# Where GpSimd makes the low part of g, where w_out's rows are split, and whether ScalarE copies level 5 before or after it writes g's high part

**Trace summary.** One profiled execution on the slowest core, in us unless ns is written; L12 is line 12 of the kernel. 1 busy time (PEld: TensorE's weight loads), 2 busy tenths in 40 slices (PEclk: granted clock), 3 DMA queues, 4 the chain that ended last, 5 costly groups with the idle time before them and its releaser, 6 DMA issues.

```text
span 1374.7 us, 26477 instructions
## 1 busy us (share of the span) xinstructions
PE 1333.7 (97%) x10837; PEld 1238.2 (90%) x10837; DVE 885.4 (64%) x1354; ACT 568.5 (41%) x975; POOL 625.3 (45%) x721
## 2 busy tenths in 40 slices
PE   7799899999999999999999999999999999999999
PEld 6788899999999999998999999999999999999998
DVE  7785757575757575466666666666666666666666
ACT  5564444444444444453333323333223444333341
POOL 8677666464656666456212212121212644444330
PEclk9999999999999999999999999999999999999999
DMA  9535343434443430212101010110101112222211
GB/s 158 112 90 79 82 52 92 51 93 50 95 51 93 51 93 4 92 42 75 35 12 35 12 35 12 35 36 12 35 24 46 46 47 69 70 69 69 63 42 46
DMA packets 240200, 79.34 MB, mean 58 GB/s; under 512 B 189136, under 2 KB 238544, under 8 KB 240080
## 3 DMA queue, kind: packets, MB, share of 16 engines
q1 hardware_dynamic: 201680, 74.11, 22.8%
q10 hardware_dynamic: 38400, 3.55, 2.1%
HBM read 67.83 MB, written 9.78 MB: 56 GB/s over the span
## 4 chain that ended last, share of the span: by engine, by line
PE 82%; POOL 7%; ACT 4%; issue 4%; DVE 2%; DMA 0%; ACTq 0%; SPq 0%; POOLq 0%; DVEq 0%
PE bank L1912 10%; PE bank L1910 10%; PE bank L1911 10%; PE bank L1846 9%; PE bank L1847 9%; PE bank L1845 9%; PE bank L1818 4%; PE bank L1577 3%; PE bank L1575 3%; PE bank L1576 3%; PE bank L1819 3%; PE bank L1820 3%; POOL g_l L833 3%; PE bank L1630 3%; POOL k_T L770 1%
## 5 line engine op out<-in xcount | busy, mean ns | idle before, releaser
L1524 DVE SCALAR_TENSOR_TENSOR acc<-bank,p_n,acc 128x384 f32<-128x384 f32 x384 | 234.9, 612 | 68.0 <-PE bank L1912 63.0
L1912 PE MATMUL bank<-w_h,h_l 128*128 128x384 f32 x768 | 257.2, 335 | 0.0
L1910 PE MATMUL bank<-w_h,h_h 128*128 128x384 f32 x768 | 257.1, 335 | 0.0
L1911 PE MATMUL bank<-w_l,h_h 128*128 128x384 f32 x768 | 256.9, 335 | 0.0
L833 POOL TENSOR_TENSOR g_l<-sig,g_h 128x384 fp32r<-128x384 f32 x128 | 162.5, 1270 | 174.7 <-ACT g_h L1085 174.7
L1508 DVE TENSOR_TENSOR bank<-bank,x_copy 128x512 f32<-128x512 f32 x192 | 124.5, 694 | 165.9 <-ACT x_copy L1182 102.4
L1847 PE MATMUL bank<-xs,we_l 128*128 128x512 f32 x528 | 206.4, 391 | 0.0
L1846 PE MATMUL bank<-xs,we_h 128*128 128x512 f32 x528 | 206.3, 391 | 0.0
L1845 PE MATMUL bank<-xs,we_h 128*128 128x512 f32 x528 | 205.4, 389 | 0.7 <-issue 0.7
L883 POOL TENSOR_TENSOR we_l<-we_raw,we_h 128x384 fp32r<-128x384 f32 x96 | 96.5, 1032 | 214.8 <-ACT we_h L1150 214.8
L1182 ACT ACTIVATE x_copy<-bank 128x512 f32<-128x512 f32 x144 | 86.1, 598 | 222.0 <-PE bank L1847 221.6
(11 more groups left out here) (156 smaller groups left out, 2380.2 us busy)
## 6 DMA issues: line engine op xcount, KB each, us to landing
we_raw<-in_moe_w SPq DMA_DIRECT2D x32, 384.0 KB, 4.0
w_raw<-in_moe_w SPq DMA_DIRECT2D x32, 384.0 KB, 3.3
v_sb<-in_v SPq DMA_DIRECT2D x48, 96.0 KB, 2.7
x_dram<-work SPq DMA_DIRECT2D x8, 576.0 KB, 4.2
x_raw<-x_dram SPq DMA_DIRECT2D x12, 384.0 KB, 4.3
f_raw<-in_f_logit SPq DMA_DIRECT2D x56, 72.0 KB, 2.2
q_raw<-in_q SPq DMA_DIRECT2D x56, 72.0 KB, 2.0
k_raw<-in_k SPq DMA_DIRECT2D x56, 72.0 KB, 2.1
```

The costliest lines, as they stand in the source:

```text
L1524: dve.scalar_tensor_tensor(acc[:, pr * TT + i, :], y_bank[y % 3][:, 0:DM], p_n[:, col:col + 1], acc[:, pr * TT + i, :], ALU.mult, ALU.add) ...
L1910: pe.matmul(dst, hh, wh, start=f == 0, stop=False)
L1911: pe.matmul(dst, hh, wl, start=False, stop=False)
L1912: last = pe.matmul(dst, hl, wh, start=False, stop=f == 1)
```

**Old kernel.**

| what | before |
|---|---|
| median of 3 runs | 1372.28 us (1370.68 to 1372.92) |
| profiled execution, its own time | 1376.48 us |
| profiled execution, span | 1374.7 us |
| TensorE busy | 1333.7 us (97%) |
| VectorE busy | 885.4 us (64%) |
| ScalarE busy | 568.5 us (41%) |
| GpSimd busy | 625.3 us (45%) |
| mean granted clock of TensorE | 0.995 |
| longest chain, by engine | PE 82%, POOL 7%, ACT 4%, issue 4%, DVE 2% |

**Computes.**

```python
# attention, per batch (4) and head (8), D = 48
f = 1 / (1 + np.exp(-f_logit))
for t in range(S):                                   # S = 768
    state = f[:, :, t, :, None] * state + np.einsum('bhd,bhe->bhde', k[:, :, t], v[:, :, t])
    y[:, :, t] = np.einsum('bhd,bhde->bhe', q[:, :, t], state)
# dense layer on x = y as (3072, 384); w_in (384, 2048), w_out (2048, 384)
h = x @ w_in
g = h * (1.0 / (1.0 + np.exp(-1.702 * h)))
x2 = g @ w_out
# experts: p = normalised domain_probs, w1 (4, 384, 1024), w2 (4, 1024, 384)
for e in range(E):
    out += p[:, e:e + 1] * (np.maximum(x2 @ w1[e], 0.0) @ w2[e])
```

**Patch.** Four edits, all in `both` and its plan. (1) In the first `both`, w_out's rows 8 to 15 are split one step earlier in the list: a row in slots 0, 1, 7 and 10 to 15 instead of slots 0, 7 and 10 to 16. (2) In slot 5 GpSimd writes g_l of block 4 between its second and third diagonal product; before, it came after the third one and the fade of level 3. (3) In slot 8 ScalarE copies level 5's scores right after the sigmoid; g_h of block 7, which stood between them, is written in slot 9, behind the split of level 6 and ahead of the sigmoid of block 9, and GpSimd writes g_l of block 7 in slot 9 behind its first cross product. (4) GpSimd's second cross product moves from slot 9 to slot 10, behind level 6's fade and g_l of block 8.

```diff
-    by_pool = {0: rows_left[0:1], 7: rows_left[1:2]} | {10 + i: rows_left[2 + i:3 + i] for i in range(7)}
+    by_pool = {0: rows_left[0:1], 1: rows_left[1:2], 7: rows_left[2:3]}
+    by_pool |= {10 + i: rows_left[3 + i:4 + i] for i in range(6)}
...
-    plan[9] = [("cross", 0), ("cross", 1), ("split", 6), ("q_fade", 6), ("level", 6), ("cross_sum", 0), ("cross_sum", 1), ("cross_sum", 2)]
-    plan[10] = [("cross", 2), ("k_rows", 0), ("k_copy", 0)]
+    plan[9] = [("cross", 0), ("split", 6), ("q_fade", 6), ("level", 6), ("cross_sum", 0), ("cross_sum", 1), ("cross_sum", 2)]
+    plan[10] = [("cross", 1), ("cross", 2), ("k_rows", 0), ("k_copy", 0)]
...
+    SQUARE_SLOT = 8
-    LOW_LAST = (4, 5, 7, 8, 9, 10)
+    LOW_LAST = (4, 7, 8, 9, 10)
+    LOW_BETWEEN = 5
... (GpSimd, both)
-                    if 1 <= slot <= FT and slot not in LOW_LAST:
+                    if 1 <= slot <= FT and slot not in LOW_LAST and slot != LOW_BETWEEN:
                         gelu_low(n, slot - 1)
                     for s in plan[slot]:
                         step(*s, n1, a, b)
-                    if slot in LOW_LAST:
+                        if s == ("diagonal_of", 1):
+                            gelu_low(n, LOW_BETWEEN - 1)
+                        if s == ("cross", 0):
+                            gelu_low(n, SQUARE_SLOT - 1)
+                    if slot in LOW_LAST and slot != SQUARE_SLOT:
                         gelu_low(n, slot - 1)
... (ScalarE, both)
+                    if slot == SQUARE_SLOT + 1:
+                        gelu_high(n, slot - 2)
                     if slot < FT:
                         gelu_sigmoid(n, slot)
-                    if 2 <= slot < FT:
+                    if 2 <= slot < FT and slot != SQUARE_SLOT:
                         gelu_high(n, slot - 1)
```

**Estimate beforehand.** TensorE was taken to bound the kernel, so only its waits could shrink: 9 + 3 + 2 - 4 = 10 us less gave 1362.5, taken as 1363.5 us because small waits tend to come up again; range 1358 to 1370.

**Outcome.** About level: a run takes 0.32% less time than it did.

| what | before | after |
|---|---|---|
| median | 1372.97 us (1370.68 to 1373.22, 6 runs) | 1368.3 us (1365.49 to 1370.3, 6 runs) |
| ratio to before | | 0.9968 (0.9955 to 0.9981) |
| profiled execution, time / span | 1376.48 / 1374.7 us | 1368.82 / 1367.1 us |
| first call of `both` | 79.87 us | 76.89 us |
| calls 2 to 7 together | 414.06 us | 409.82 us |

A call's length is measured here from ScalarE's first read of x2 (L1093 before, L1102 after) to the next call's first read; the first call begins at TensorE's first matmul of the dense layer (64.52 us before, 64.07 after). The change makes the kernel 4.7 us faster, about 0.3%. The lengths of calls and the waits come from one profiled execution of each kernel; that of the kernel before took 3.5 us more than its median and that of the kernel after 0.5 us, so the two profiles lie further apart (7.6 us of span) than the medians do.

What follows compares the result with a forecast made beforehand.

Steps and rivals of the forecast that it cites:

- 9 us for g_l: Slot 5: g_l of block 4 over 2 us earlier ends TensorE's wait, 1.30 us there; 9 us over seven calls.
- I keep 3 for w_out's rows: First call: w_out's rows one step earlier should drop 6 us; 3 counted, as VectorE's band copies stand close behind.
- 2 us of the split's 3.4: Slot 8: squares and level 6's split start 0.5 us earlier, so 2 us of TensorE's 3.4 us wait go.
- The sigmoid of block 9 is about 1.1 us later; I expect slack for it: g_h of block 7, also waiting for its g_l, delays block 9's sigmoid about 1.1 us; slack expected to absorb it.
- The cross sums end about 0.6 us later: The second cross product behind the fade ends the cross sums, which feed the band, about 0.6 us later in the stream.
- It waits up to 1 us more in most calls: 4 us: TensorE, arriving some 1.6 us earlier, waits up to 1 us more before the y matmuls in most calls; 4 us lost.
- The strongest way to the other side: g_l of block 7 late for slot 9's `layer_out`, band late in slot 13: each over 1.5 us per call, ending at 1376.

**Why the gain came out at half.**

The prediction was 1363.5 us, 9.5 below before, in a range from 1358 to 1370; measured were 1368.3, 4.7 below. The direction was right, and so was the mechanism: the waits that were named went, and the band took part of it back. The step that failed is the size of what slots 8 to 10 do: the prediction gave them 2 us for level 6's split, took 4 us back for the band (the table of scores that the cross sums feed and that the y matmuls of slot 13 need), and so had them 2 us slower in all. Alone on the kernel before they cost 6.6 us (1379.64 against 1373.01), and taking them out of the changed kernel gave 8.0 us (1360.25 against 1368.3).

**The main cause of the measured outcome** is a sum of two opposite parts. Moving g_l of block 4 ahead of the third diagonal product gives 8.0 us, w_out's rows one step earlier about 4.8 more (1365.03 against 1360.25), 12.8 us together. The edits of slots 8 to 10 take 8 of them back. Between the profiled executions with and without these edits it is 8.6 us, in two places:

- 4.85 us in calls 2 to 7, which is the band. GpSimd's cross products end later, VectorE's sums and five transfers of the band follow them, and the y matmuls wait 7.4 us instead of 0.8, against 2.1 us that level 6 starts earlier. With the cross products and sums of the changed kernel cut to half, the waits fell to 2.0 us, these calls became 5.5 us shorter and the kernel took 1360.33. With the edits of slots 8 to 10 alone the whole loss lies here (5.5 us; the first call is 0.3 us shorter).
- 3.8 us in the first call, which the prediction did not have: a wait of TensorE of 2.13 us in slot 5 and 3.4 us at half clock behind it. It comes with the move of block 7's g (3.1 us with that move alone added) and not with the move of the cross product (0.3 us shorter); its cause stays open, as said below.

Point by point:

- *"9 us for g_l."* Nearly right: 8.0 us with this edit alone. The 1.30 us of call 4 went, and the band came along (its cross sums end 1.26 us earlier in the call). One reading was off without a consequence: g_h of block 4 ends at 299.26, 0.2 us behind the start of the third product and not ahead of it.
- *"I keep 3 for w_out's rows."* Too careful by about 2: the difference between two kernels that differ in it alone is 4.8 us. The reason for keeping only half did not show: in the first call of the kernel with w_out's rows and slot 5 changed and nothing else, the first y matmuls do not wait for the band copies. What is left there are 0.7 us for a product of VectorE that stands behind two splits of w_in, and 0.8 us for the state.
- *"2 us of the split's 3.4."* Right. The row of the wait went, but level 6's matmuls start only 0.33 to 0.43 us earlier behind the product ahead of them, 2.1 to 2.2 us in calls 2 to 7, since a gap of 0.14 us stays in each call.
- *"The sigmoid of block 9 is about 1.1 us later; I expect slack for it."* It is 1.35 us later behind TensorE's product of block 9 (it starts 1.59 us after that product's end instead of 0.24), and TensorE does not wait for block 7's g_l in the steady calls of the changed kernel. But the slack was judged on TensorE's side only. On GpSimd the same move shows up as 0.63 us of standing for g_h of block 7, and as a g_l of block 8 of 1.73 us instead of 1.01: the later sigmoid pushed VectorE's product and its fade of level 6 (312.83 to 314.47) over that g_l (from 313.62). GpSimd was slowed by 0.72 us by work of VectorE that ran beside something else before. This g_l takes 1.73 us in all six calls 2 to 7 of the changed kernel, and 1.01 or 1.02 in all six when g of block 7 alone is put back.
- *"The cross sums end about 0.6 us later."* The term that was mis-sized: 1.37 us later with the edits alone (41.13 against 39.76 behind the call's start). The sum had one product behind the fade, less the idle time before it; the wait and the slower g_l of the line above were missing.
- *"It waits up to 1 us more in most calls: 4 us."* The waits for the band are 6.5 us, 5.6 more than before: 1.33, 1.65, 1.97, 0.57, 0.74 and 0.24 us in calls 2 to 7, where there were 0.23 in call 3 and 0.69 in call 4. Each call had less slack than the delay took.
- *The strongest way to the other side: block 7's g_l too late in slot 9 and the band too late in slot 13, over 1.5 us each in each of seven calls, 1376.* Half of it came, the band, at 0.2 to 2.0 us a call; for block 7's g_l TensorE does not wait. The price does not follow from its own terms: two waits of 1.5 us in seven calls are 21 us against 14 of gain, about 1380.
- Not foreseen: in the first call TensorE stands 2.13 us in slot 5, and its clock is granted at 0.52 of full speed, close to the 1.2 GHz level, for the 3.5 us from 86. In the kernel before, the wait of 2.3 us in slot 6 of the first call had been followed by the same (0.53 from 89 to 92.5); the change took that wait away, and with the new one in slot 5 the low clock came back. Without the edits of slots 8 to 10 neither is there, and the first call takes 73.12 us instead of 76.89.

What stays open is that wait of slot 5. In the profiled executions it is in all three kernels that have both g of block 7 in slot 9 and the move in slot 5 (2.13, 3.44 and 2.89 us), and in none of the three that have the latter without the former, although nothing that runs before slot 8 differs between them, apart from w_out's rows in one of the kernels without it. In the three the transfer of 16 KB on the instruction queue near it starts 0.5 to 2.2 us after the start of level 3's matmuls (82.44 against 81.96 in the changed kernel), in the kernel before and in those without the wait 1.4 to 2.3 us ahead of it. In all three TensorE goes on 2.3 to 2.7 us after the start of that transfer. A late load of TensorE's instructions would fit; no run isolates it. The Trainium skill's page "Runtime: NRT & Kernel Launch", section "Instruction fetch mechanics", has instructions loaded in blocks of 16 KiB and says that this is mostly hidden. The trace agrees with the size (85 packets, 1.39 MB on that queue, one for every 255 of TensorE's 21674 matmuls and weight loads); whether this is a place where it is not hidden, no run here shows.

**What to carry to other kernels.**

An operation moved to a free-looking place on a side engine has two prices: what waits for it, and what stands behind it on that engine. Follow the second to the next transfer and to where the result is used; a path through memory of 5.7 to 7.8 us, as the band's is here, cannot catch up, and a gain on the bounding engine ahead of it becomes a wait. Where a change has several edits with gains and losses of the same size, time them apart: here two of them were worth 12.8 us and the rest cost 8.

**What the runs showed of the hardware.**

GpSimd and VectorE slow each other down on fp32 elementwise work with operands in SBUF: the same g_l of 128x384 took 1.01 us alone and 1.73 us when it overlapped 0.85 us of VectorE's fade, 0.72 us more, almost the overlap. The fade (128x768) took 1.64 us there, beside GpSimd's fade and this g_l, and 0.94 in slot 8 of the same call. The Trainium skill's page "SBUF — State Buffer", section "SBUF: two separate sides", says that the two share a port pair that one instruction holds whole, so that the other blocks (for VectorE, with two inputs in SBUF against an instruction of GpSimd that reads SBUF); the trace agrees in size.

A wait of TensorE of 2 us can be followed by some 3.5 us at half clock, in which three matmuls take 0.96 us instead of 0.52. It did after waits of 2.29 us (kernel before) and 2.13 us (changed kernel) in the first call and after 1.96 us in call 4 of the kernel with slots 8 to 10 alone, but not after 1.97 us in call 4 of the changed kernel nor after 2.08 us in call 3 of the kernel with slots 8 to 10 alone, where the granted clock stayed at 1.00.
